# Gathers of 92 rows in the second half, and planning moved into the expert blocks, in a kernel of retention, top-1 experts and a dense layer

## The edit

The zero row of `x_all` goes from its end to its start, so that an empty slot's sum is an index by itself, and a block of zeros for the late tiles is left out. Gathers fetch 128 and 92 rows, and the transposes work on as many. The first gather's index is formed before the choice of tile 10, and slabs 2 and 3 are loaded behind that gather. TensorE's order between attention and the first block changes, with fewer filling matmuls (`spin`). The second block's row and slab are found from the first expert's count alone, ahead of the plan, and its gather is issued outside the loop. The plan is made at the end of the first block, the token records in two parts in the second block. Two loads of constants at the start become one.

```diff
-    put("pair", [t, P * np.arange(B * C) - B * S])
+    put("pair", [t + 1, P * np.arange(B * C)])
@@ SyncE (sp) @@
-                sp.dma_start(x_all[t * P:(t + 1) * P, :], x_rows[:, t % 4, :]).then_inc(row_sent[t % 4], 16)
+                sp.dma_start(x_all[t * P + 1:(t + 1) * P + 1, :], x_rows[:, t % 4, :]).then_inc(row_sent[t % 4], 16)
...
-            sp.dma_start(cst[:, first:second], consts[:, first:second]).then_inc(odec_landed, 16)
-            sp.dma_start(cst[:, second:], consts[:, second:]).then_inc(const_landed, 16)
+            sp.dma_start(cst[:, first:], consts[:, first:]).then_inc(const_landed, 16)
...
-                if t == NT - 2:
-                    load_slab(2)
...
-                if t == 2:
-                    sp.wait_ge(y_cleared, 1)
-                    sp.dma_start(x_all[N - LATE * P:N, :].rearrange("(p a) d -> p (a d)", p=P),
-                                 y_sorted[:, 14 * BANK:16 * BANK]).then_inc(zero_row_sent, 16)
             send_rows(NT - 1)
+            for r in range(2):
+                sp.wait_ge(slots_landed[r], 16)
+            load_slab(2)
             load_slab(3)
+            def load_next(row, slab, i):
+                for r in range(2):
+                    sp.dma_start(row_next[:, r:r + 1], slot_token[ds(row + r * P, P), :]).then_inc(row_next_landed, 16)
+                for j in range(RING):
+                    sp.wait_ge(split_done, RING * i + j + 1)
+                    sp.dma_start(stage[:, j, :], slabs[ds((slab + j) * P, P), :]).then_inc(slab_landed[j], 16)
             sp.wait_ge(token_sent, 16 * NT)
+            sp.wait_ge(second_ready, 1)
+            row = sp.value_load(second[0:1, 0:1], min_val=0, max_val=N)
+            slab = sp.value_load(second[0:1, 1:2], min_val=0, max_val=RING)
+            load_next(row, slab, 0)
             sp.wait_ge(plan_ready, 1)
...
-            with sp.Fori(0, last_i) as i:
+            with sp.Fori(1, last_i) as i:
...
@@ GpSimd (pool) @@
-            def gather():
-                for r in range(2):
+            def gather(rows=x_all):
+                for r, m in enumerate(HALVES):          # HALVES = (128, 92)
                     nc.gpsimd.indirect_dma_start(
-                        out=slot_rows[:, r, :], out_offset=None, in_=x_all,
-                        in_offset=bass.IndirectOffsetOnAxis(ap=row_block[:, r:r + 1], axis=0)
+                        out=slot_rows[0:m, r, :], out_offset=None, in_=rows,
+                        in_offset=bass.IndirectOffsetOnAxis(ap=row_block[0:m, r:r + 1], axis=0)
                     ).then_inc(slots_landed[r], 16)
...
-            gather()
+            gather(x_all[0:(NT - LATE) * P + 1, :])
             scatter(NT - 2)
             scatter(NT - 1)
             for i in range(4):
                 pool.wait_ge(row_sent[i], 16 * NT // 4)
-            pool.wait_ge(plan_ready, 1)
+            pool.wait_ge(row_next_landed, 32)
+            pool.wait_ge(xt_ready, 2)
+            take_index().then_inc(row_block_ready, 2)
+            pool.wait_ge(const_ready, 1)
+            pool.wait_ge(row_block_ready, 2)
+            gather()
+            pool.wait_ge(blocks_ready, 1)
...
-            with pool.Fori(0, last_i) as i:
+            with pool.Fori(1, last_i) as i:
...
@@ ScalarE (act) @@
             clear(4, 8)
+            act.wait_ge(y_ready, NT)
+            act.wait_ge(state_ready, to_state(NT - 1))
+            act.wait_ge(v_scaled, NT)
+            clear(8, 12)
             for b in range(2):
                 act.wait_ge(xt_ready, b + 1)
                 nc.scalar.activation(x_hi[:, 2 * b:2 * b + 2, 0:BLOCK], ps_late[:, b], ACT.Copy).then_inc(xt_hi_done, 1)
...
-            clear(8, 14)
+            clear(12, 14)
...
@@ VectorE (dve), last tile and hand-over @@
-                if t:
-                    choose(t - 1)
                 if t == NT - 1:
                     dve.wait_ge(first_ready, 1)
                     then(nc.vector.reduce_sum(first_sum[:, :], ps_first, AX.X))
-                    nc.vector.tensor_scalar(row_block[:, :], first_sum[:, :], float(N), None, ALU.add
-                                            ).then_inc(row_first_ready, 1)
+                    nc.vector.tensor_copy(row_block[:, :], first_sum[:, :]).then_inc(row_first_ready, 1)
+                if t:
+                    choose(t - 1)
...
-            for n in (6, 7):
-                split_first(n)
-            for b in range(2):
-                ...                                     # x_lo of the first block, now behind blocks_ready
+            nc.vector.tensor_scalar(second_more[:, :], count[:, 0:1], cap_f[:, 0:1], float(BLOCK), ALU.min, ALU.is_gt)
             then(nc.vector.tensor_scalar(blocks[:, :], count[:, :], cap_f[:, 0:1], None, ALU.min))
+            nc.vector.tensor_scalar(second[:, 0:1], second_more[:, :], float(BLOCK - N), float(N), ALU.mult, ALU.add)
+            nc.vector.tensor_scalar(second[:, 1:2], second_more[:, :], -float(RING), float(RING), ALU.mult, ALU.add
+                                    ).then_inc(second_ready, 1)
...
-            ...                                         # the plan, here before the first block
+            nc.vector.tensor_scalar(n_blocks[:, 1:2], start[:, E:E + 1], -1.0, None, ALU.add).then_inc(blocks_ready, 1)
+            for b in range(2):
+                ...                                     # x_lo
+            for n in (5, 6, 7):
+                split_first(n)
@@ VectorE, moe_block(i, last) @@
+                    if f == 5 and isinstance(i, int) and i == 1:
+                        places_of_tokens()
                 hidden_lo(2 * KT - 1)
                 split_lo(3, RING * i + 4)
+                if isinstance(i, int) and i == 0:
+                    plan_blocks()
+                elif isinstance(i, int):
+                    gates_of_tokens()
                 split_lo(0, RING * i + RING + 1)
...
             moe_block(0, False)
-            records_of_tokens()
-            with dve.Fori(1, last_i) as i:
+            moe_block(1, False)
...
+            with dve.Fori(2, last_i) as i:
@@ TensorE (pe) @@
-            spin(3)
+            spin(2)
             route(NT - 1)
+            logits(NT - 1)
             late_rows(NT - 2)
-            logits(NT - 1)
-            spin(5)
             rank_rows(NT - 1)
-            gathered_rows()
+            gathered_rows(0)
             pe.wait_ge(picked_summed, NT)
             nc.tensor.matmul(ps_count, ones[:, :], picked[:, :], start=True, stop=True).then_inc(count_ready, 1)
+            gathered_rows(1)
             late_rows(NT - 1)
-            spin(3)
+            pe.wait_ge(blocks_ready, 1)
...
-                for r in range(2):
+                for r, m in enumerate(HALVES):
                     pe.wait_ge(slots_landed[r], n * 16)
                     for k in range(KT):
-                        done = nc.tensor.transpose(ps_xt[:, r, k, :], slot_rows[:, r, k * P:(k + 1) * P], ident)
+                        done = nc.tensor.transpose(ps_xt[:, r, k, 0:m], slot_rows[0:m, r, k * P:(k + 1) * P],
+                                                   ident[0:m, 0:m])
...
+                        if one_by_one and f == 0 and k % 2 == 0:
+                            pe.wait_ge(xt_split, k // 2 + 1)
```

More of the change, by code:

```diff
@@ L80, in constants @@
     put("token", P * np.arange(B * C)[None, :] + t[:, None])
-    put("pair", np.stack([np.broadcast_to(t[:, None], (P, B * C)),
-                          np.broadcast_to(P * np.arange(B * C) - B * S, (P, B * C))], axis=2))
+    put("pair", np.stack([np.broadcast_to(t[:, None] + 1, (P, B * C)),
+                          np.broadcast_to(P * np.arange(B * C), (P, B * C))], axis=2))
     put("select", (t % COLS)[:, None] == np.arange(H)[None, :])
@@ L147, in build @@
         ident = const("ident")
-        first, second = place["causal"][1], place["odec"][1]
+        first = place["causal"][1]
         wg = sb("wg", [P, KT, COLS], F32)
@@ L226, in build @@
         n_blocks = sb("n_blocks", [P, 2], I32)
+        second_more = sb("second_more", [P, 1], F32)
+        second = sb("second", [P, 2], I32)
         top_all = sb("top_all", [P, NT], F32)
@@ L238, in build @@
         causal_landed = sem("causal_landed")
-        odec_landed = sem("odec_landed")
         const_landed = sem("const_landed")
@@ L268, in build @@
         count_ready = sem("count_ready")
+        second_ready = sem("second_ready")
+        blocks_ready = sem("blocks_ready")
         plan_ready = sem("plan_ready")
@@ L357, in send_rows @@
                 sp.wait_ge(rows_copied, t + 1)
-                if t == NT - LATE:
-                    sp.wait_ge(zero_row_sent, 32)
-                sp.dma_start(x_all[t * P:(t + 1) * P, :], x_rows[:, t % 4, :]).then_inc(row_sent[t % 4], 16)
+                sp.dma_start(x_all[t * P + 1:(t + 1) * P + 1, :], x_rows[:, t % 4, :]).then_inc(row_sent[t % 4], 16)
             def load_slab(j):
@@ L367, in _ @@
```

(143 more changed lines are left out.)

4 lines of the change are left out of this document (removed).

## The computation

```python
# B, H, S, D = 2, 8, 768, 64;  N = B*S = 1536 tokens of 512;  E = 8, F = 1024;  F2 = 2048
for t in range(S):
    state = gamma * state + einsum('bhd,bhe->bhde', k[:, :, t], v[:, :, t])
    y[:, :, t] = scale * einsum('bhd,bhde->bhe', q[:, :, t], state)
x = y.transpose(0, 2, 1, 3).reshape(N, 512)
expert_idx = argmax(x @ w_gate, axis=1)          # the first `capacity` tokens of each expert are kept
h = maximum(einsum('ecd,edf->ecf', disp, w1), 0) # disp: the kept rows of x, by expert
out[i] = gate_w[i] * einsum('ecf,efd->ecd', h, w2)[expert_idx[i], pos[i]]
result = maximum(out @ w_in, 0) ** 2 @ w_out
```

## Baseline

| | us |
|---|---|
| median of 3 runs | 529.63 |
| lowest, highest | 529.54, 530.65 |
| the profiled execution's own time | 527.79 |
| its span in the profile | 526.0 |
| busy in the span: TensorE (PE) | 500.7 |
| VectorE (DVE) | 280.5 |
| ScalarE (ACT) | 266.7 |
| GpSimd (POOL) | 138.4 |

### Its profile

How to read it: one execution, slowest core, us unless ns; L and a number is a source line. 1 busy time by engine, 2 the same in 40 slices (tenths; PEclk the granted TensorE clock), 3 DMA queues, 4 the chain that set the end, 5 groups by cost and what they waited for, 6 DMA issues and landing times.

```text
span 526.0 us, 8889 instructions
## 1 busy us (share of the span) xinstructions
PE 500.7 (95%) x3144; PEld 437.8 (83%) x3144; DVE 280.5 (53%) x519; ACT 266.7 (51%) x427; POOL 138.4 (26%) x123
## 2 busy tenths in 40 slices
PE   7997988699999999999999999999999999999993
PEld 6886877689999999999888888888888888888882
DVE  3665758668688778887663232434334235342111
ACT  4544746647667577568563353453434337333211
POOL 1432530120110110581142121352212235122212
PEclk9999899999999999999999999999999999999997
DMA  8999781854764764766742322216123223100002
GB/s 286 274 301 314 219 212 28 353 199 165 276 244 169 269 238 166 276 232 164 241 162 92 146 82 80 83 77 239 80 80 101 102 117 94 65 0 0 0 0 80
DMA packets 21014, 82.91 MB, mean 158 GB/s; under 512 B 6656, under 2 KB 6912, under 8 KB 13824
## 3 DMA queue, kind: packets, MB, share of 16 engines
q1 hardware_dynamic: 17696, 73.16, 40.9%
q0 software_dynamic: 3008, 7.36, 4.2%
q10 hardware_dynamic: 288, 2.10, 1.4%
HBM read 75.72 MB, written 6.89 MB: 157 GB/s over the span
## 4 chain that ended last, share of the span: by engine, by line
PE 81%; issue 5%; DMA 4%; DVE 3%; POOL 2%; ACT 1%; SPq 1%; DVEq 0%; POOLq 0%; ACTq 0%
PE ps L321 49%; PE ps L341 17%; PE ps L343 8%; DMA slot_rows<-x_all,row_block 3%; PE ps L1050 2%; DMA cap_i<-capacity 1%; PE ps L1172 1%; PE ps L1041 1%; PE ps L1033 1%; PE ps L1060 1%; ACT w_hi L563 1%; PE ps L1077 1%; POOL out L520 1%; POOL y_sorted L450 0%; DVE w_lo L738 0%
## 5 line engine op out<-in xcount | busy, mean ns | idle before, releaser
L321 PE MATMUL ps<-w_hi,h_split 128*128 128x512 f32 x384 | 125.0, 389 | 0.0
L738 DVE TENSOR_TENSOR w_lo<-stage,w_hi 128x2048 fp32r<-128x2048 f32 x46 | 104.6, 2289 | 34.4 <-ACT w_hi L563 34.4
L321 PE MATMUL ps<-x_split,w_hi 128*128 128x512 f32 x384 | 118.4, 389 | 0.7 <-DVE x_split L947 0.7
L515 POOL TENSOR_TENSOR square<-relu 128x512 f32<-128x512 f32 x48 | 64.3, 1339 | 190.3 <-ACT relu L705 189.9
L563 ACT ACTIVATE w_hi<-stage 128x2048 fp32r<-128x2048 f32 x54 | 102.2, 1907 | 11.8 <-PE ps L321 11.8
L990 DVE TENSOR_TENSOR h_split<-square,h_split 128x512 fp32r<-128x512 f32 x48 | 33.2, 692 | 134.8 <-POOL square L515 134.8
L705 ACT ACTIVATE relu<-ps 128x512 f32<-128x512 f32 x48 | 28.6, 596 | 130.3 <-PE ps L321 130.3
L321 PEld LDWEIGHTS ps<-x_split,w_hi 128*128 128x128 f32 x384 | 72.0, 188 | 15.9 <-DVE x_split L947 1.0
L321 PEld LDWEIGHTS ps<-w_hi,h_split 128*128 128x128 f32 x384 | 72.1, 188 | 15.1
L341 PE MATMUL ps<-h_split,w_hi 128*128 128x440 f32 x256 | 81.9, 378 | 0.5 <-DVE w_lo L738 0.5
L341 PE MATMUL ps<-x_split,w_hi 128*128 128x440 f32 x256 | 79.5, 371 | 2.6 <-DVE relu L892 2.0
(11 more groups left out here) (137 smaller groups left out, 543.8 us busy)
## 6 DMA issues: line engine op xcount, KB each, us to landing
stage<-slabs SPq DMA_DIRECT2D x54, 1024.0 KB, 4.8
y_sorted<-tiles_in SPq DMA_DIRECT2D x21, 512.0 KB, 8.7
x_all<-x_rows SPq DMA_DIRECT2D x12, 256.0 KB, 9.0
stage<-slabs ACTq DMA_DIRECT2D x2, 1024.0 KB, 11.7
y_sorted<-tiles_in SPq DMA_DIRECT2D x4, 256.0 KB, 6.9
x_all<-y_sorted SPq DMA_DIRECT2D x1, 512.0 KB
cst<-consts SPq DMA_DIRECT2D x1, 293.0 KB, 6.0
cst<-consts SPq DMA_DIRECT2D x1, 256.0 KB, 6.8
```

Of the source, the lines that this page charges most:

```text
L321: done = nc.tensor.matmul(out_ap, w[a], x[b], start=first and n == 0, stop=last and n == 2)
L515: nc.gpsimd.tensor_tensor(square[:, f % 2, :], relu[:, f % 2, :], relu[:, f % 2, :], ALU.mult).then_inc(f_square, 1)
L738: nc.vector.tensor_tensor(w_lo[:, j, :], stage[:, j, :], w_hi[:, j, :].bitcast(F32), ALU.subtract).then_inc(split_done, 1)
```

## Timing with the edit

Faster: a run takes 1.4% less time than it did.

The changed kernel takes 522.81 us (median of 4, 522.29 to 524.99) against 530.14 us (529.54 to 531.52) for the kernel before beside it: ratio 0.9862, 95% interval 0.9823 to 0.9901, or 7.3 us less. On a second chip the ratio was 0.9853 (0.9795 to 0.9912). The two profiled executions show less, 524.99 us against 527.79 us: that of the kernel before was faster than all its timed runs, that of the changed kernel slower than its other three.

The account below looks back on a forecast made before the run. TensorE was taken to bound the kernel's middle, leaving gains in the hand-over from attention to the blocks: 1 + 1 + 4 + 1 + 1 + 0.5 = 8.5 us, so 529.6 - 8.5 = 521.1 us, range 517 to 525 us.

Parts of the forecast that it names:

- its largest term: Second gather, before the expert blocks: 4.0 us of TensorE waiting and about 1 us of clock loss go.
- First gather: Before the first block: earlier index, 220 rows for 256 and two slabs loaded behind it take 1 us off.
- the new order: Attention to first block: transposing the gather's halves while the rest goes on, and three spins less, take off 1 us.
- Second gather: Issued some 8 us sooner, no longer behind plan and loop's loads: 4.0 us wait and about 1 us clock loss go.
- The whole wait goes: At the second gather: TensorE's entire 4.0 us wait for it disappears.
- the 1.7 us that the forecast started from: TensorE's loss in the hand-over's two stretches, 29 and 20 us, at granted clocks of 0.97 and 0.96.
- VectorE: TensorE's 2.0 us of waits for hidden sums go as plan and records move; 1 us is given back.
- 92 rows: Later transposes, of 92 rows, save perhaps 0.5 us in all.
- The way to a slower result: Late slabs and planning inside two blocks make TensorE wait about 5 us in each: 535 us; chance of slower 0.03.

Follow-up runs that it names:

- two variants of the kernel: Kernel before without the zeros, slab 2 still early: 529.77 us, ratio 0.9972; changed kernel with both transfers put back: 526.95 us, ratio 0.9921.

## Looking back

### Why the prediction was right, and where it was not

The forecast was 521 us, 517 to 525 us; 522.81 us was measured. That the sum came out so near is partly luck: its largest term, 5 us for the second gather and the clock, failed, and time came off in places for which it had no term.

The main cause of the 7.3 us, as far as the runs can tell, is what the change does to the DMA engines ahead of the first expert block. It drops 512 KB of zeros and loads slabs 2 and 3, 2 MB, only behind the first gather. These two edits alone made the kernel before 1.06% faster (medians 528.54 us against 534.66 us, interval 0.68 to 1.44%), where the whole change gave 1.47% on the same chip. The rest of the change without them gave 0.79% on another chip (medians 526.95 us against 531.08 us, interval 0.47 to 1.10%). That each of the two parts counts is shown; that the transfers are the larger one is likely but not shown, since the intervals overlap.

How the late slabs help is seen at the first gather. In five traces with slab 2 loaded during attention TensorE waits 1.7 to 5.9 us for it, and from the last attention tile to the first block it takes 17.2 us on average; in six with the late slabs the wait is 0.2 to 2.0 us and the way 13.7 us. The first block starts at 85.9 us on average in the five and at 81.3 us in the six. Most of the 17.2 us comes from two variants of the kernel (20.9 and 20.5 us); the kernel before itself takes 14.8 us on average, so in it the collision is the smaller part.

**First gather, 1 us for it and 1 us for the new order.** The first of these held: the wait for the gather fell from 1.9, 1.7 and 2.7 us to 0.7 and 0.2 us. The order gave nothing: from the last tile to the first block the changed kernel needs 14.0 and 13.8 us, the kernel before 14.1, 13.9 and 16.6 us. What nine filling matmuls fewer (the forecast says three) should have saved is spent in front of them: they wait 1.8 us for a split of weights that the change moved behind the rank of tile 10. Behind that wait the granted clock is 0.50, the 1.2 GHz level, from 70 to 73 us in one trace and from 75 to 78 us in the other; over the whole way it is 0.88 in both traces, 1.00, 1.00 and 0.90 in the three of the kernel before, an estimated loss of 0.12 x 14.0 = 1.7 us. With the two transfer edits alone, and so with the old order, it is 1.00.

**What the forecast has no term for: the way to the last tile.** The first block starts 85.6 - 81.6 = 4.0 us sooner, mean against mean, and 3.1 us of that lie ahead of the last attention tile (70.8 and 67.7 us). The late slabs cannot have done this, since slab 2 was issued behind the last tile load before, too. The zeros, written at about 22 us, could have; but the last tile starts at 66.5 to 72.4 us in five traces with them and at 64.8 to 69.8 us in six without, so this is not shown, and part of it may be chance.

**Second gather, 4 us of waiting and 1 us of clock.** This step failed. "The whole wait goes" was put for 4.0 us, yet TensorE still waits 3.8 and 5.1 us. Its second half is issued at 89.13 us instead of 94.46 us, 5.3 us sooner and not 8 us: the row numbers need the last scatter, issued at about 76 us in either kernel, and this takes 5.95 us, with slabs 2 and 3 issued 0.2 us after it. The half itself then takes 9.78 us instead of 8.27 us beside the slabs of the second block, though it is 92 rows and no longer 128; with those slabs held back it took 5.4 us, but then the second block waited 5.5 us behind the held slab. So load stands in the second gather's way. The clock gave nothing back either: over the 45 us from the first block's start it is 0.92 in both traces of the changed kernel, and 0.96, 0.92 and 0.92 before; the 1.7 us that the forecast started from were those of the one trace with 0.96.

With the two transfers put back as they were and the rest of the change kept, the second gather was not waited for at all. That is not the forecast gain: there the first gather was waited for 5.9 us, so that the first block started only at 87.0 us, 5.1 us ahead of the issue of the second gather's last half instead of 9.6 us. For both gathers together TensorE waits 5.9, 5.7 and 6.0 us in the kernel before, 4.5 and 5.3 us in the changed one and 5.9 us there: the wait moves between them, and about 1 us of it goes. Alone the two parts of the change gained 1.06% and 0.79%, 1.85% in sum, the whole 1.47% and 1.38%; the intervals are too wide to call this difference shown.

**VectorE, 1 us for plan and records.** The waits for hidden sums did vanish. With plan and records put back they were 1.0 us, and the kernel took 527.52 us against the changed kernel's 528.01 us on the same chip. With intervals of 0.5% either way, 1 us can be neither shown nor ruled out.

**92 rows, 0.5 us.** Eight transposes take 0.92 us (at 122.6 us) instead of 1.03 us (at 125.8 us before); over six such sets that is 0.7 us, a size too small to be tested here, and it was not run by itself.

**The way to a slower result**, slabs and plan that hold up ScalarE and VectorE in the first two blocks, did not come: from the first block to the end the changed kernel takes 443.7 and 444.8 us, the kernel before 444.4 to 445.2 us.

Open: by what way the rest of the change gains its 0.79%; how the zeros, 0.28% alone with an interval that reaches 0, and the late slabs, 0.46% alone (interval 0.15 to 0.77%), share the 1.06%; and why the same kernel reaches its last tile up to 4.9 us later in one execution than in the next.

### What to carry to other kernels

Where several stages share the DMA engines, ask of each transfer that is moved which load stands behind it next: a gather that is issued sooner gains only if the engines are free when it comes. Before a waiting time is booked as a gain, follow the chain to what would be waited for next: here the wait for two gathers moved from one to the other and hardly shrank. A wait that is gone because the stage ahead of it ended later is no gain; compare from a point ahead of both to the end. Where DMA decides the pace, take several traces before a difference of a few us is given to a stage.

### What the runs showed of the hardware

The second half of a gather, 92 rows of 2 KB, took 5.4 us from issue to use with the slab loads held back, 9.8 us beside them, and 11.9 us with a slab and the last rows in front of it. Behind a wait of 1.8 us between attention and the first block the granted clock was 0.50 for 3 us. And timed runs of one kernel on one core spread over 526.9 to 533.5 us (23 runs on one chip), 1.2%. In its three traces the difference lies ahead of the first block: they differ by 7.3 us at its start and by 0.8 us from there to the end.
